# Attention folded into a two-layer MLP: v loaded after half of w_in1, the attention matrix folded by halves, five split chunks of q and k in place of three

## The diff under test

In the order of the kernel: chunks 2, 4, 6, 8 and 10 are split (before 4, 6 and 8). v's first rows are requested behind all of q and k and two quarters of w_in1, and w_in1 passes through two buffers, at another address, without waiting for the scores. The transposes of the attention matrix and the casts behind them are done in two halves, in two banks. The combinations of the later quarters of the folded weights go from VectorE to GpSimd, two of the first four combinations of x from GpSimd to VectorE, and the first transposes of v move behind the squares. GpSimd's subtractions for the weights are in three parts in place of two. In the first group, and at the start of the second layer, several operations stand at other places of the engines' programs.

```diff
@@ -18,7 +18,6 @@
 X_POOL = 4
-TURN_AT = (17, 18, 19, 20)
@@ -62,8 +61,7 @@
     loads = [(sum(sizes[:c]), n) for c, n in enumerate(sizes)]
-    split_loads = [4, 6, 8]
-    V_AFTER = 8
+    split_loads = [2, 4, 6, 8, 10]
@@ -126,7 +124,7 @@
 
-        qk_places = [(56 + 2 * t) if t < 15 else 2 * (t - 15) if t < 43 else 116 if t == 43 else 86 for t, n in loads]
+        qk_places = [(56 + 2 * t) if t < 15 else 2 * (t - 15) if t < 43 else 116 if t == 43 else 130 for t, n in loads]
@@ -138,7 +136,7 @@
         w_out1_raw = at(116, "w_out1_raw", [P, NF, C], F32)
-        w_in1_raw = at(148, "w_in1_raw", [P, QUARTERS, KC, BANK], F32)
+        w_in1_raw = at(122, "w_in1_raw", [P, 2, KC, BANK], F32)
@@ -161,6 +159,7 @@
         scores, sums = acc[:, 0], acc[:, 1]
+        turned = [bank_a[:, 0:C], bank_c[:, 0:C]]
@@ -278,16 +277,18 @@
                 sp.dma_start(qk[c][:, 1], k_tiles[:, t:t + n, :]).then_inc(qk_loaded[c], 16)
-                if c == V_AFTER:
+            sp.dma_start(tau_sb[:, :], tau.to_broadcast([P, 1])).then_inc(tau_loaded, 16)
+            for g in range(QUARTERS):
+                if g >= 2:
+                    sp.wait_ge(w_in1_lo_ready, g - 1)
+                sp.dma_start(w_in1_raw[:, g % 2], w_in1_rows[g]).then_inc(w_in1_loaded[g], 16)
+                if g == 1:
                     load_v(0)
-            sp.dma_start(tau_sb[:, :], tau.to_broadcast([P, 1])).then_inc(tau_loaded, 16)
-            sp.wait_ge(scored, max(order.index(c) + 1 for c in split_loads))
-            for g in range(QUARTERS):
-                sp.dma_start(w_in1_raw[:, g], w_in1_rows[g]).then_inc(w_in1_loaded[g], 16)
+            sp.wait_ge(w_in1_lo_ready, QUARTERS)
             sp.wait_ge(scored, len(loads))
             sp.wait_ge(squared, len(squares))
             sp.dma_start(w_out1_raw[:, :, :], w_out1_rows).then_inc(w_out1_loaded, 16)
-            sp.wait_ge(wi_lo_ready, 8)
+            sp.wait_ge(wi_lo_ready, 12)
...
@@ -340,15 +341,21 @@
 
-            pool.wait_ge(v_turned, 4)
-            for i, (a, b) in enumerate(((0, 1), (2, 4), (2, 0), (3, 5))):
-                if i in (1, 3):
-                    pool.wait_ge(x_combined, i // 2 + 1)
+            def w_in1_low(g):
+                pool.wait_ge(w_in1_hi_ready, g + 1)
+                nc.gpsimd.tensor_tensor(w_in1_lo[:, g], w_in1_raw[:, g % 2], w_in1_hi[:, g].bitcast(F32),
+                                        ALU.subtract).then_inc(w_in1_lo_ready, 1)
+
+            def combine_x0(i, a, b):
+                pool.wait_ge(v_turned, 4)
+                pool.wait_ge(x_combined, i)
                 nc.gpsimd.tensor_tensor(xr[:, 4 + i, :], xr[:, a, :], xr[:, b, :], ALU.subtract).then_inc(x_combined, 1)
-            for g in range(QUARTERS):
-                pool.wait_ge(w_in1_hi_ready, g + 1)
-                nc.gpsimd.tensor_tensor(w_in1_lo[:, g], w_in1_raw[:, g], w_in1_hi[:, g].bitcast(F32),
-                                        ALU.subtract).then_inc(w_in1_lo_ready, 1)
+
+            for g in range(3):
+                w_in1_low(g)
+            w_in1_low(3)
+            combine_x0(2, 2, 0)
+            combine_x0(3, 3, 5)
@@ -367,15 +374,31 @@
                 pool.wait_ge(wi_hi_ready, ready)
-                pool.wait_ge(wi_lo_ready, 2 * u)
-                for part in (slice(0, 4), slice(4, 7)):
+                pool.wait_ge(wi_lo_ready, 3 * u)
+                for part in (slice(0, 2), slice(2, 4), slice(4, 7)):
                     nc.gpsimd.tensor_tensor(wi_lo[:, g, part, cols], raw[:, part.start + 1:part.stop + 1, :],
                                             wi_hi[:, g, part, cols].bitcast(F32), ALU.subtract).then_inc(wi_lo_ready, 1)
 
+            def combine_w1(g):
+                raw = wr[g]
+                pool.wait_ge(fold0_read, g)
+                pool.wait_ge(fold1_read, g)
+                if g == 1:
+                    pool.wait_ge(wi_lo_ready, 6)
+                nc.gpsimd.tensor_tensor(raw[:, 4], raw[:, 0], raw[:, 2], ALU.add).then_inc(w1_combined, 1)
+                nc.gpsimd.tensor_tensor(raw[:, 6], raw[:, 1], raw[:, 0], ALU.subtract).then_inc(w1_combined, 1)
+                pool.wait_ge(w1_combined, 4 * g - 3)
+                nc.gpsimd.tensor_tensor(raw[:, 5], raw[:, 4], raw[:, 1], ALU.subtract).then_inc(w1_combined, 1)
+                pool.wait_ge(w1_combined, 4 * g - 1)
+                nc.gpsimd.tensor_tensor(raw[:, 7], raw[:, 3], raw[:, 5], ALU.subtract).then_inc(w1_combined, 1)
+
+            combine_w1(1)
             for u in range(2, GROUPS):
                 if u % 2 == 0:
                     for at_ in range(2 * u - 4, 2 * u):
                         split_wo1(at_)
+                if u in (2, 3):
+                    combine_w1(u)
...
@@ -451,17 +474,18 @@
 
-            pe.wait_ge(exps_ready, KC)
             for m in range(KC):
+                pe.wait_ge(exps_ready, m + 1)
                 for j in range(KC):
-                    mm = nc.tensor.transpose(bank_a[:, j * C + m * P:j * C + (m + 1) * P],
-                                             att[:, m, j * P:(j + 1) * P], ident[:, :])
-            mm.then_inc(att_turned, 1)
+                    mm = nc.tensor.transpose(turned[m][:, j * P:(j + 1) * P], att[:, m, j * P:(j + 1) * P], ident[:, :])
+                mm.then_inc(att_turned, 1)
             keep_warm(WARM_SPLIT)
 
             def fold(g, m):
                 if m == 0:
                     pe.wait_ge(w_in1_lo_ready, g + 1)
+                if g == 0:
+                    pe.wait_ge(att_T_lo_ready, m + 1)
@@ -469,7 +493,6 @@
 
-            pe.wait_ge(att_T_lo_ready, 1)
@@ -519,9 +542,9 @@
                 if s == 0 and g < 2:
-                    pe.wait_ge(wi_lo_ready, 4)
+                    pe.wait_ge(wi_lo_ready, 6)
                 elif s % PAIRS == 0:
-                    pe.wait_ge(wi_lo_ready, 2 * (s // PAIRS * GROUPS + g + 1))
+                    pe.wait_ge(wi_lo_ready, 3 * (s // PAIRS * GROUPS + g + 1))
@@ -583,14 +606,14 @@
                 act.wait_ge(w_in1_loaded[g], 16)
-                nc.scalar.activation(w_in1_hi[:, g], w_in1_raw[:, g], ACT.Copy).then_inc(w_in1_hi_ready, 1)
+                nc.scalar.activation(w_in1_hi[:, g], w_in1_raw[:, g % 2], ACT.Copy).then_inc(w_in1_hi_ready, 1)
 
             def split_x(s, i):
                 n = width(s % PAIRS)
                 if i == 0 and s >= 2:
                     act.wait_ge(hid_made[C21], GROUPS * (s - 1))
-                elif i == 0 and s == 1:
-                    act.wait_ge(wo_lo_ready, NF)
+                elif s == 1:
+                    act.wait_ge(wo_lo_ready, 4 * (i // 2 + 1))
@@ -605,18 +628,18 @@
 
-            for i in range(2):
-                split_x(0, i)
             split_w_in1(2)
+            split_w_in1(3)
+            split_x(0, 0)
             for m in range(KC):
                 act.wait_ge(scores_scaled, m + 1)
                 nc.scalar.activation(att[:, m, :], att[:, m, :], ACT.Exp, bias=neg_max[:, m:m + 1],
                                      accum_out=row_sum[:, m:m + 1]).then_inc(exps_ready, 1)
-            split_w_in1(3)
-            act.wait_ge(att_turned, 1)
-            nc.scalar.activation(att_T_hi[:, :, :], bank_a[:, :].rearrange("p (j i) -> p j i", j=KC), ACT.Copy) \
-                .then_inc(att_T_hi_ready, 1)
-            for i in range(2, COMBOS):
+            for m in range(KC):
+                act.wait_ge(att_turned, m + 1)
+                nc.scalar.activation(att_T_hi[:, :, m * P:(m + 1) * P], turned[m].rearrange("p (j i) -> p j i", j=KC),
+                                     ACT.Copy).then_inc(att_T_hi_ready, 1)
+            for i in range(1, 4):
@@ -625,11 +648,14 @@
                                  scale=inv_sum[:, 0:1]).then_inc(w0_hi_ready, 1)
+            split_x(0, 4)
             act.wait_ge(w0_combined, 1)
             nc.scalar.activation(wi_hi[:, 0, A22:A12 + 1, :], halves[1], ACT.Copy,
                                  scale=inv_sum[:, 1:2]).then_inc(w0_hi_ready, 1)
+            split_x(0, 5)
             act.wait_ge(w0_combined, 4)
             nc.scalar.activation(wi_hi[:, 0, S1:S4 + 1, :], wr[0][:, 4:8, :], ACT.Copy).then_inc(w0_hi_ready, 1)
+            split_x(0, 6)
@@ -698,15 +724,15 @@
                         read_fold(3)
-                    if k < 6:
-                        split_wi1(k + 2)
+                    if 3 <= k < 8:
+                        split_wi1(k)
                 if 0 < s <= PAIRS:
                     if k == 0:
                         stage_y(s - 1, 0)
                     if k == 2:
                         stage_y(s - 1, 1)
                 if s + 1 < STEPS:
-                    i = k - (9 if s == 0 else 3 if s == MOVE else 6)
+                    i = k - (9 if s in (0, PAIRS) else 3 if s == MOVE else 6)
@@ -720,14 +746,21 @@
                     split_gated(C22, G - 1)
+                if G == 1:
+                    split_wi1(2)
                 make_ramp(C11, G)
+                if G == 0:
+                    split_gated(C11, G)
```

(64 more changed lines are left out.)

## The program it belongs to

```python
qn = q / (norm(q, axis=tokens) + 1e-6);  kn = likewise
a  = softmax(kn.T @ qn / tau)                 # 256 x 256
x  = v @ a                                    # 6016 x 256
h  = x @ w_in1;  y   = (h * clip(h + 3, 0, 6) / 6) @ w_out1
h  = y @ w_in2;  out = (relu(h) ** 2) @ w_out2
```

## Where the time went without the edit

| | |
|---|---|
| median of 3 runs | 1056.71 us (1056.17 to 1058.0) |
| profiled execution: time, span | 1058.27 us, 1056.5 us |
| mean granted TensorE clock | 0.994 |
| TensorE busy (matmuls) | 1029.6 us, 97% |
| VectorE busy | 793.7 us, 75% |
| ScalarE busy | 668.0 us, 63% |
| GpSimd busy | 135.5 us, 13% |
| q and k: read over the span | 12.3 MB of the 33.03 MB read |

### One profiled run, no edit

One profiled execution on the slowest core, in us unless ns is written; L12 is line 12 of the kernel. 1 busy time (PEld: TensorE's weight loads), 2 busy tenths in 40 slices (PEclk: granted clock), 3 DMA queues, 4 the chain that ended last, 5 costly groups with the idle time before them and its releaser, 6 DMA issues.

```text
span 1056.5 us, 13553 instructions
## 1 busy us (share of the span) xinstructions
PE 1029.6 (97%) x4624; PEld 864.5 (82%) x4624; DVE 793.7 (75%) x1210; ACT 668.0 (63%) x1119; POOL 135.5 (13%) x147
## 2 busy tenths in 40 slices
PE   8888999999999999999999999999999999999997
PEld 6766788888888888888998878888888888888996
DVE  5778887876876886886877887787787787787765
ACT  6567566666666666666767665666665666565653
POOL 3479300000000000100136640000000000000000
PEclk9989999999999999999999999999999999999999
DMA  9631101101101101101012200003003002100101
GB/s 325 227 115 41 41 1 40 41 1 41 41 1 40 36 1 40 31 12 54 15 40 81 75 21 31 1 1 80 0 1 80 1 1 75 41 1 0 41 1 35
DMA packets 68836, 46.21 MB, mean 44 GB/s; under 512 B 51104, under 2 KB 60832, under 8 KB 68768
## 3 DMA queue, kind: packets, MB, share of 16 engines
q1 hardware_dynamic: 68768, 45.36, 14.4%
HBM read 33.03 MB, written 12.32 MB: 43 GB/s over the span
## 4 chain that ended last, share of the span: by engine, by line
PE 84%; POOL 4%; DMA 3%; SPq 3%; DVE 3%; issue 1%; ACT 1%; DVEq 0%; POOLq 0%; ACTq 0%
PE acc L509 15%; PE acc L505 15%; PE acc L506 15%; PE bank_bc L482 7%; PE bank_bc L484 7%; PE bank_bc L483 7%; PE bank_a L483 4%; PE bank_a L484 4%; PE bank_a L482 4%; PE bank_e L484 2%; PE bank_e L483 2%; PE bank_e L482 2%; SPq L251 2%; POOL wi_lo L372 1%; DVE gated_lo L900 1%
## 5 line engine op out<-in xcount | busy, mean ns | idle before, releaser
L900 DVE TENSOR_TENSOR gated_lo<-gated,gated_hi 128x512 fp32r<-128x512 f32 (+1 forms) x384 | 269.8, 704 | 117.0 <-ACT gated_hi L692 116.7
L505 PE MATMUL acc<-gated_hi,wo_lo 128*128 128x512 f32 (+1 forms) x768 | 296.1, 386 | 0.6 <-ACT gated_hi L692 0.5
L509 PE MATMUL acc<-gated_lo,wo_hi 128*128 128x512 f32 (+1 forms) x768 | 296.1, 386 | 0.7 <-DVE gated_lo L900 0.7
L506 PE MATMUL acc<-gated_hi,wo_hi 128*128 128x512 f32 (+1 forms) x768 | 295.9, 385 | 0.0
L692 ACT ACTIVATE gated_hi<-gated 128x512 fp32r<-128x512 f32 (+1 forms) x384 | 236.0, 615 | 29.0 <-PE acc L509 27.4
L505 PEld LDWEIGHTS acc<-gated_hi,wo_lo 128*128 128x128 f32 x768 | 144.2, 188 | 28.5 <-ACT gated_hi L692 1.4
L509 PEld LDWEIGHTS acc<-gated_lo,wo_hi 128*128 128x128 f32 x768 | 144.2, 188 | 28.5 <-DVE gated_lo L900 1.5
L506 PEld LDWEIGHTS acc<-gated_hi,wo_hi 128*128 128x128 f32 x768 | 144.2, 188 | 26.9
L482 PE MATMUL bank_bc<-xs_hi,wi_hi 128*128 128x512 f32 (+1 forms) x384 | 149.0, 388 | 5.2 <-DVE h L919 2.3
L483 PE MATMUL bank_bc<-xs_lo,wi_hi 128*128 128x512 f32 (+1 forms) x384 | 148.0, 385 | 0.0
L484 PE MATMUL bank_bc<-xs_hi,wi_lo 128*128 128x512 f32 (+1 forms) x384 | 148.0, 385 | 0.0
(11 more groups left out here) (123 smaller groups left out, 1339.3 us busy)
## 6 DMA issues: line engine op xcount, KB each, us to landing
qk<-q_dram SPq DMA_DIRECT2D x10, 512.0 KB, 8.3
qk<-k_dram SPq DMA_DIRECT2D x10, 512.0 KB, 9.3
v_raw<-v_dram SPq DMA_DIRECT2D x40, 128.0 KB, 3.2
y_dram<-y_sb SPq DMA_DIRECT2D x10, 512.0 KB, 2.6
xr<-y_dram SPq DMA_DIRECT2D x10, 512.0 KB, 5.0
out_dram<-out_sb SPq DMA_DIRECT2D x40, 128.0 KB, 2.5
w_in_raw<-w_in_dram SPq DMA_DIRECT2D x4, 512.0 KB, 5.9
w_out_raw<-w_out_dram SPq DMA_DIRECT2D x1, 2048.0 KB, 9.2
```

The costliest lines, as they stand in the source:

```text
L505: nc.tensor.matmul(to, wo_lo[:, f, cols], gated_hi[:, tile, 0:n], start=(upper and g == 0), stop=False)
L506: nc.tensor.matmul(to, wo_hi[:, f, cols], gated_hi[:, tile, 0:n], start=False, stop=False)
L509: mm = nc.tensor.matmul(to, wo_hi[:, f, cols], gated_lo[:, tile, 0:n], start=False, stop=(not upper and g == GROUPS - 1))
L900: nc.vector.tensor_tensor(gated_lo[:, tile, 0:n], gated[:, tile, 0:n], gated_hi[:, tile, 0:n].bitcast(F32), ALU.subtract) \
```

## Measured

The kernel now needs 0.89% less time.

The changed kernel takes 1048.24 us (median of 4 runs, 1047.68 to 1048.97), beside 1057.36 us for the kernel before in the same runs: a ratio of 0.9911, 95% interval 0.9891 to 0.9931, so 9.1 us less. The profiled execution has a span of 1046.8 us in place of 1056.5 us.

What follows compares the result with a forecast made beforehand. The prediction took a serial chain to bound the kernel up to about 120 us, with TensorE busy in every slice behind it; 3.8 + 1 + 1 + 1 + 1 = 7.8 us gave 1049.0 us, range 1044.5 to 1054.0.

Steps and rivals of the forecast that it cites:

- v's place in the queue: In the scores: v's 1 MB inside the q and k queue slows transfers; without it q and k land some 7 us earlier.
- TensorE's wait of 3.78 us: In the scores: TensorE waits 3.78 us for the next chunk at 35.42 because transfers stall; the change removes this.
- The 3.8 us: Front of the kernel: norms ready about 4 to 5 us earlier, about 1 us of it lost again, leaving 3.8 us.
- the late quarters of w_in1: Before the exponentials: w_in1's third and fourth quarters, requested after GpSimd's subtractions and cast first, lose about 1 us.
- Halving the attention matrix, 1 us: At the attention transposes: halving them lets the first half's casts overlap the second exponential, gaining 1 us.
- The clock, 1 us: Before the transposes: the idle 5.00 us shrinks, so the granted clock of 0.66 in 60-70 us may recover, gaining 1 us.
- The first groups, 1 us: In the first groups: combinations move from VectorE to GpSimd, already over 90% busy at 80-110 us; net gain 1 us.
- The second layer's start, 1 us: At the second layer's start: later combining of x removes most of 1.41 us idle in 600-620 us, gaining 1 us.

## Afterwards

### Why the prediction was right, and where only its sum was

**v's place in the queue is the main cause, and was named.** The prediction said that v's 1 MB, in the middle of q and k, stalls the scores, and that with w_in1 freed from its wait the front would gain 3.8 us at the exponentials. With v put back alone into the queue, everything else changed, the kernel took 1053.4 us beside 1057.9 us for the kernel before: 5.5 us of the 9.4 that the ratio 0.9911 stands for are gone. The first exponential, at 60.26 us before and 56.43 after, came at 60.63. Moving v alone in the old kernel (with its first transposes, as it must be) brought 3.6 us; why no more is said at the first groups below.

**The path was partly another.** The prediction put the stall on TensorE's wait of 3.78 us. With v put back and all else changed TensorE had no such gap; ScalarE waited 3.0 us for data, and the squares were summed at 47.8 us in place of 44.1. There the dip in bandwidth reaches the exponentials through the squares. In the kernel before, TensorE's gap did count, by the path that the prediction named: w_in1 was requested at 47.20 us, when TensorE was through with chunk 8, and the square root, whose input was there at 51.9, started at 54.12 behind the casts.

**The 3.8 us came out by luck, from two misjudged terms.** The square root came 6.5 us earlier (47.66 for 54.12), where the prediction counted 4 to 5 us. That was right for the squares' sum (4.9 us earlier) and the root's input (4.3), but the end of the root's wait behind the casts of w_in1, some 2.2 us, which the prediction named, is not in its sum. It counted 1 us lost to the late quarters of w_in1; from the square root to the first exponential it takes 8.77 us in place of 6.14, so 2.6 us are lost. The causes are two waits that end almost together: VectorE waits 2.89 us for scores, because the fifth split chunk now comes behind the norms on TensorE, and the fourth quarter of w_in1, loaded only once GpSimd has freed a buffer, is cast right in front of the exponentials. With three chunks split again the first wait was gone and the norms were applied 4 us earlier, but the exponential came only 1.05 us earlier, because the second wait was left; the kernel took 1047.9 us, no measurable difference from the 1048.2 with five. Moving v alone in the old kernel, with all four quarters of w_in1 in buffers of their own, had the exponential at 53.7 us.

**Halving the attention matrix, 1 us: failed.** With it whole again, the stretch from the exponential to the first product was 12.12 us, with halves 12.13. The prediction looked at the overlap with the second exponential and not at VectorE's program, which now has two combinations of x (58.01 to 59.49 us) in front of the low halves, so that the first half waits there.

**The clock, 1 us: the mechanism holds, the term was too small.** Before, TensorE was idle for 5.00 us before the transposes, the granted clock was 0.66 in 60 to 70 us, the ten products behind the transposes took 2.34 us in place of 1.28, and the first twelve fold products 4.0 us where the next twelve took 2.7. After, it was idle for 0.80 us and the clock was 1.00. The old kernel with v moved alone keeps the old fold in every part, had an idle time of 0.81 us, and took 12.40 us from the first exponential to the first product: 1.45 us less than the 13.85 before, of the 1.7 that the whole change gained there. The fold started 3.7 us behind the exponential in it, before 4.4, after 3.5; so the earlier start is for the most part the clock as well, and not the cast of w_in1's fourth quarter that ScalarE no longer has in between. But an idle time doesn't fix the price. With three chunks split again it was 5.14 us and the clock 0.66 in 50 to 60 us, and the stretch took 12.32 us, only 0.2 more than with five: there the clock was back after two fold products, before it was back after six. Why, no run shows. That run also tells where the shorter idle time of the changed kernel comes from: the fifth split chunk keeps TensorE busy until just before the transposes.

**The first groups, 1 us: the term mis-sized.** They brought 3.3 us: the first step of the layers takes 89.0 us in place of 92.3. With the combinations back on VectorE and the old order, it took 92.3 again and the kernel 1051.8 us beside 1058.8 us, 3.2 us more than the change by the ratios. The prediction set GpSimd's added work against VectorE's relief, though TensorE waited for VectorE there: 3.1 of its 4.4 us of idle time in the first step of the kernel before. It is also what lets the earlier front count: moving v alone had the exponential 6.5 us earlier, and the first step then took 96.1 us, 3.8 us more than before, half of it idle time and half products at a lower clock behind a wait of 3.2 us for VectorE.

**The second layer's start, 1 us: open.** TensorE's idle time there fell from 2.03 to 0.52 us, and the whole stretch behind the first step from 884.4 to 883.5 us. With the old order put back alone the kernel took 1050.2 us beside 1058.8 us, by the ratios 1.5 us more than the whole change but not clear of the noise; in its traced execution the idle time was 1.26 us and that stretch 883.2 us. Two kernels that keep the new order had 1.4 us of idle time there.

The terms add up to 7.8 us, where the two spans differ by 9.7: from the first exponential to the first product 1.7 us were gained in place of 2 (none by the halves, and more by the clock), in the first groups 2.3 us more than said, and at the second layer 0.1 us less. The medians differ by 9.1 us, and the predicted time of 1049.0 us was 0.8 us above the measured one. That closeness owes something to luck: the mechanism of each large term holds, but their sizes missed in both directions.

### What to carry to other kernels

A load that nobody needs yet still costs if it stands in the middle of a queue that feeds the critical stage; look at the rate in slices for a dip, and then at every engine that the starved data passes through, not only at the one with the largest gap. When a front is shortened, ask which engine is next: here an exponential that came 6.5 us earlier was worth 3.6 us at the end while VectorE's program behind it stayed as it was, and the wait that arose cost TensorE its clock on top. An overlap is worth nothing while something else stands in front of it in the program of the engine that should use it; and a buffer shared by two turns puts the engine that frees it on the path of the next load.

### What the runs showed of the hardware

v's load is 1 MB in pieces of 256 bytes (in 22 to 31 us, 4248 of the 4452 packets are under 512 B). While it runs, the rate is 131 to 179 GB/s, against 410 to 428 in the six slices before: some 60% of the bandwidth is gone. By the chain of waits SyncE's queue was held for up to 4.59 us at one of v's eight transfers. The Trainium skill, on its page "DMA: Bandwidth & Descriptors", section "Why small descriptors are slow (HBM only)", names two mechanisms and for one of them states an overhead of 27% for a descriptor of 256 bytes. The loss here is larger than that, and the measurement decides; what makes up the rest no run shows.

VectorE's `gated_lo` subtraction, whose inputs both lie in SBUF, takes 0.70 us in the mean of its 384 executions and 1.40 us in the mean of the two at 83.45 us of the kernel before, in the middle of GpSimd's subtractions of weights. The Trainium skill, on its page "SBUF — State Buffer", section "SBUF: two separate sides", says that such an operation and one of GpSimd that reads SBUF exclude each other. The longer times agree with that; that one waits for the whole of the other, these rows don't show. It didn't make the move of the combinations to GpSimd a loss: the first step still gained 3.3 us.

TensorE's clock: behind idle times of 5.00, 5.14 and 4.89 us the granted clock of the stretch of 10 us that follows or holds them was 0.66, 0.66 and 0.74 (before, with three chunks split, and with v put back), a mean between the levels of 1.2 and 2.4 GHz. The fold products then took 0.43 us apiece (from start to start) in place of 0.23 in the kernel before, but in the kernel with three split chunks the clock was back after the first two of them. With v moved alone, behind a wait of 3.22 us in the first step, the clock was 0.86 and 0.80 in 85 to 90 and 90 to 95 us.
